# Opening the last block of an attention and mixture-of-experts kernel without GpSimd's drain

## The edit

The last block is opened with `no_gpsimd_drain=True`. With it the engines other than GpSimd still drain at the block's end, GpSimd does not, and the barrier that follows is made of semaphore instructions alone. The first block's opening is as it was, and so are all the bodies of both.

```diff
         rows_read = sem("rows_read")
         rows_known = sem("rows_known")
         planned = sem("planned")
-        block = ctx.enter_context(nc.Block())
+        block = ctx.enter_context(nc.Block(no_gpsimd_drain=True))
```

## The program it belongs to

```python
def _attn_ref(q, k, v):                       # q, k, v: (4, 8, 576, 64), block-causal mask
    scores = np.where(mask, scale * np.matmul(q, k.transpose(0, 1, 3, 2)), -1e9)
    ...
    return np.matmul(attn, v)

def _moe_ref(x, w1, w2, w3, w_out):           # x: (2304, 512), w1 and w2: (512, 1024)
    a = x @ w1
    b = x @ w2
    h = a * b @ w3
    return h @ w_out

def _moe2_ref(x, w_gate, w_noise, noise, w1, w2):   # 8 experts, w1[e]: (512, 1024), w2[e]: (1024, 512)
    noisy_logits = x @ w_gate + np.log1p(np.exp(x @ w_noise)) * noise
    # the two largest of 8 choose the experts, their softmax gives top2_w
    ...
            h = np.maximum(x[mask] @ w1[e], 0.0)
            out[mask] += top2_w[mask, k, None] * (h @ w2[e])
    return out
```

## Where the time went without the edit

| what | value |
| --- | --- |
| median of 3 runs | 1037.52 us |
| lowest and highest run | 1036.05 and 1040.57 us |
| the profiled execution's own time | 1038.99 us |
| its span | 1037.2 us |
| mean granted TensorE clock | 0.993 |
| TensorE (PE) busy | 1014.0 us, 98% of the span |
| VectorE, ScalarE, GpSimd busy | 444.2, 370.3, 530.3 us |

### Its profile

The page is one execution under the profiler, slowest core; times in us unless marked ns, Lnnn a source line. Parts: engine busy times, 40 slices in busy tenths (PEclk is TensorE's granted clock), DMA queues, the critical chain, the costliest instruction groups (busy, mean ns, idle before and its releaser), DMA issues.

```text
span 1037.2 us, 16723 instructions
## 1 busy us (share of the span) xinstructions
PE 1014.0 (98%) x5934; PEld 932.2 (90%) x5935; DVE 444.2 (43%) x935; ACT 370.3 (36%) x683; POOL 530.3 (51%) x416
## 2 busy tenths in 40 slices
PE   7999999999999999999999999999999999999996
PEld 5999999888989898989899998989898989898985
DVE  5788888774224242433325753222222323222221
ACT  6999889853213122222223413212120212121110
POOL 8689899530000202020202127978788887877742
PEclk8999999999999999999999999999999999999998
DMA  8787987393960101010402175362627172634303
GB/s 169 175 187 194 207 207 175 83 282 104 369 264 1 61 0 61 0 61 0 142 1 78 53 233 158 100 165 94 159 58 199 16 211 52 193 71 142 41 9 44
DMA packets 73986, 124.97 MB, mean 120 GB/s; under 512 B 13377, under 2 KB 30913, under 8 KB 73938
## 3 DMA queue, kind: packets, MB, share of 16 engines
q1 hardware_dynamic: 65218, 104.05, 34.4%
q0 software_dynamic: 8640, 20.00, 9.6%
q10 hardware_dynamic: 80, 0.29, 0.1%
HBM read 78.73 MB, written 36.67 MB: 111 GB/s over the span
## 4 chain that ended last, share of the span: by engine, by line
PE 74%; DVE 1%; issue 0%; POOLq 0%; ACT 0%; DVEq 0%
PE ps_turn L1714 13%; PE ps_x L1690 10%; PE ps_b L1690 10%; PE ps_x L1779 10%; PE ps_a L1761 9%; PE ps_b L1761 9%; PE ps_small L1714 8%; PE ps_a L1670 2%; PE ps_small L1662 1%; PE ps_turn L1652 1%; PE ps_small L1644 0%; POOLq L969 0%; PE ps_turn L1802 0%; PE ps_small L1645 0%; DVE y_tile L1455 0%
## 5 line engine op out<-in xcount | busy, mean ns | idle before, releaser
L1217 POOL DMA_INDIRECT expert_rows<-x_rows,slot_idx x36 | 41.7, 1157 | 306.1 <-DVE slot_idx L1590 296.9
L1274 POOL DMA_INDIRECT out<-y_tile,out_rows x40 | 63.2, 1580 | 75.5 <-DVE y_tile L1455 71.4
L1317 ACT CAST xT_high<-ps_a 128x512 fp32r<-128x512 f32 x40 | 23.3, 587 | 188.8 <-PE ps_a L1670 188.8
L1392 ACT COPY prod<-ps_a 128x384 f32<-128x384 f32 x48 | 23.0, 479 | 162.1 <-PE ps_b L1761 162.1
L1597 DVE TENSOR_TENSOR prod<-ps_b,prod 128x384 f32<-128x384 f32 x48 | 26.7, 557 | 123.9 <-ACT prod L1392 123.9
L1690 PE MATMUL ps_b<-xT_high,w_high 128*128 128x256 f32 (+3 forms) x256 | 77.5, 303 | 0.0
L1690 PE MATMUL ps_x<-xT_high,w_high 128*128 128x256 f32 (+3 forms) x256 | 76.9, 300 | 0.0
L1690 PE MATMUL ps_x<-xT_low,w_high 128*128 128x256 f32 (+3 forms) x256 | 76.8, 300 | 0.0
L1690 PE MATMUL ps_x<-xT_high,w_low 128*128 128x256 f32 (+3 forms) x256 | 76.8, 300 | 0.0
L1690 PE MATMUL ps_b<-xT_low,w_high 128*128 128x256 f32 (+3 forms) x256 | 76.8, 300 | 0.0
L1690 PE MATMUL ps_b<-xT_high,w_low 128*128 128x256 f32 (+3 forms) x256 | 76.8, 300 | 0.0
(11 more groups left out here) (272 smaller groups left out, 3008.8 us busy)
## 6 DMA issues: line engine op xcount, KB each, us to landing
spare<-e_w SPq DMA_DIRECT2D x16, 1024.0 KB, 15.3
w_raw<-e_w SPq DMA_DIRECT2D x16, 1024.0 KB, 7.4
expert_rows<-zeros SPq DMA_DIRECT2D x8, 1290.0 KB, 15.7
ex_rows<-expert_rows SPq DMA_DIRECT2D x40, 258.0 KB, 3.8
k_raw<-kT SPq DMA_DIRECT2D x31, 288.0 KB, 4.9
out<-zeros SPq DMA_DIRECT2D x11, 512.0 KB, 10.6
q_raw<-qT SPq DMA_DIRECT2D x16, 288.0 KB, 4.8
q_mix<-q_top SPq DMA_DIRECT2D x16, 288.0 KB, 3.9
```

The lines of the kernel that those rows point to most:

```text
L1217: nc.gpsimd.indirect_dma_start(out=rows_dram, out_offset=bass.IndirectOffsetOnAxis(ap=slot_idx[:, k, t:t + 1], axis=0), in_=x_rows[:, t, : ...
L1274: nc.gpsimd.indirect_dma_start(out=out, out_offset=bass.IndirectOffsetOnAxis(ap=out_rows[:, j:j + 1], axis=0), in_=y_tile[j][:], in_offset ...
L1317: nc.scalar.copy(xT_high[:, :, j * P:(j + 1) * P], ps_xT[j % XS][:].rearrange("p (c t) -> p c t", t=P)).then_inc(xhigh, 1)
L1392: nc.scalar.copy(prod[f % 2][:], ps_a[f % 2][:, 0:G]).then_inc(a_copied, 1)
```

## Measured

Change in run time: -0.3%.

The changed kernel takes 1035.06 us (median of 19 runs, 1032.57 to 1037.56); the kernel before takes 1037.75 us (median of 19 runs, 1035.35 to 1043.09). The ratio is 0.997, with a 95% interval of 0.9959 to 0.998, so the change is a gain of 0.3%, clear of noise. The forecast was 1034.6 us.

What follows compares the result with a forecast made beforehand. The prediction took TensorE to bound nearly all of the kernel, with the change touching only the end behind its last matmul. It summed 1037.5 - 2.9 = 1034.6 us, between 1032.0 and 1038.0.

Steps and rivals of the forecast that it cites:

- Which part of an 8.2 us row counts: Last block's end: of GpSimd's 8.21 us drain only the 2.9 us between SyncE's drain and GpSimd's drain end is saved.
- The stores must still land, and nobody else is late: Last block's end: SyncE must still await the DMAs, until 1033.8 us; all other engines are there before that.
- The fixed cost of 3 us: GpSimd's drain at the last block's end: about 3 us beginning once DMAs have landed, supported by the first block's 3.18 us.
- no gain at all: Program's end behind the last block: it waits for GpSimd all the same, time stays 1037.5 us; chance 1 in 5.
- one more slice of 26 us at a granted clock of 0.8: Clock slower in another slice, with GpSimd's wait back: adds some 6 us, giving 1043.5 us; slower end's chance 0.03.

## Looking back

### Why the prediction was right in its number and wrong in one of its reasons

**The main cause.** The kernel got faster because GpSimd's drain at the end of the last block was the last thing to reach the barrier, 3 us behind the landing of the last store. Leaving it out took these 3 us away and no more, as SyncE waits for that landing anyway. Putting the drain alone back into the changed kernel, with the barrier of semaphores kept, gave 1037.86 us, a ratio of 1.0003 (0.9991 to 1.0015) to the kernel before, and lengthened the stretch from the last store's issue to the end of the span from 5.3 to 8.2 us.

**Which part of an 8.2 us row counts: right.** The prediction did not book the drain's 8.21 us, only the 2.9 us between SyncE's drain at 1034.0 and the end of GpSimd's at 1036.9. From the start of the last store to the end of the span the kernel before had 8.3 us and the changed one 5.3: 3.0 us. Of these about 0.2 us came back outside the span: the time less the span was 1.83 us in the median before and 2.02 us after. It was 2.01 us too when only the first block was opened in the new way, and 2.02 us with the drain put back by hand, so it goes with the new kind of opening and not with the missing drain; which instruction takes it isn't in the profile, and the prediction had no term for it. The medians differ by 1037.75 - 1035.06 = 2.7 us, the forecast said 2.9. The 2.9 us were read directly from the two drains' rows, so this number was no luck.

**The stores must still land, and nobody else is late: right.** The prediction said that SyncE still waits for the last store and that nothing else arrives late. SyncE's last wait ended 4.9 us after the last store's start before (1033.8 - 1028.9) and 4.8 us after (1030.2 - 1025.4). The row of the store itself ends after 1.54 us. The Trainium skill, "Perfetto Trace Analysis", section "DMA Instruction — SWDGE (GPSIMD)", says that such a row ends when the descriptors are written, not when the data have moved; the trace agrees, with more than 3 us between the row's end (1030.5) and the end of SyncE's wait (1033.8).

**The fixed cost of 3 us: wrong.** The prediction took the first block's GpSimd drain, 3.18 us long, for a fixed cost that begins once the DMAs have landed, and added it to the landing: 1033.8 + 3.18 = 1037.0. The sum was met by chance: no drain of these kernels has such a fixed cost, and the 3.18 us and the 2.9 us have nothing to do with each other. This is the row of GpSimd's timeline at that place, in the kernel before:

```profile
221.28 3.07 POOL L335 TENSOR_TENSOR xT<-kept 64x448 f32<-64x448 f32 x3 [8.83 <-DMA kept<-inverses]
```

GpSimd's last three multiplications ran from 221.28 to 224.35 us, and the drain's row from 221.2 to 224.4. It measured a wait for GpSimd's own arithmetic, with less than 0.1 us left for the drain; no DMA of GpSimd's stands ahead of it. A second drain straight behind another one took 0.05 us (47 ns). The Trainium skill, "Perfetto Trace Analysis", section "Sequencer-only Instruction (DRAIN, etc)", says that such a row starts when the instruction's semaphores are satisfied and ends when its execution does; the trace fits this, and shows that the wait for older work of the engine is inside the row.

**What the 3 us are.** The cost goes with the DMAs that GpSimd has issued since its last drain, and about half of it comes behind the landing. First the whole cost, in drains that had no DMA to wait for:

| drain of GpSimd | DMAs since the last drain | duration without the wait for older work | per DMA |
| --- | --- | --- | --- |
| everything landed, at the end | 76 | 6.28 us | 83 ns |
| everything landed, ahead of the last five stores | 71 | 6.10 - 0.24 = 5.86 us | 83 ns |
| straight behind another drain | 0 | 0.05 us | |

The 76 are the 36 stores of token rows and the 40 accumulating stores, counted on the page of the kernel before; 71 leave out the last five:

```profile
L1217 POOL DMA_INDIRECT expert_rows<-x_rows,slot_idx x36 | 41.7, 1157 | 306.1 <-DVE slot_idx L1590 296.9
L1274 POOL DMA_INDIRECT out<-y_tile,out_rows x40 | 63.2, 1580 | 75.5 <-DVE y_tile L1455 71.4
```

The last of the 71 was issued 21 us ahead of its drain, at 976.8 us, so it had landed: in the kernel before, these stores took 4.9 us in the median to land, and 9.4 us at most. The 0.24 us are the last conversion of GpSimd (998.05 + 0.19 = 998.24), which ended after the drain's row had begun (998.0). Each row of the table is one execution. It isn't the time since the last drain that counts: with the first block's drain left out, so that no drain stood ahead of it in the whole program, the last drain took 8.20 us as before. About half of the work stands behind the landing: in the kernel before the drain ended 2.9 us after SyncE's own, and with a copy of 4 MB under way, which kept the last landing 18 us away, it still ended 3.0 us after it. With only 5 DMAs to cover, it ended 0.1 us after it. Of the 6.28 us, the other 6.28 - 2.9 = 3.4 us then ran beside the landing of 5 us and were hidden, if the work is the same in both kernels; this is worked out, no row shows them apart. This hidden part came into the open when GpSimd was made to wait for the landing first, which made the kernel slower, 1.0032 (1.0019 to 1.0045), with 11.3 us from the last store to the end instead of 8.3.

The strongest sign is that the drain need not be left out at all. One more drain was put into the 11 us that GpSimd has idle in the last stretch, and the drain of the block's end stayed: the kernel took 1034.84 us, ratio 0.9962 (0.9947 to 0.9978), with 5.3 us from the last store to the end.

**The rivals.** The prediction gave 1 in 5 to no gain at all, because what ends the program might wait for GpSimd all the same; the gain came, and only the 0.2 us above lie outside the span. It feared one more slice of 26 us at a granted clock of 0.8, as in the first and the last slice, for some 6 us. That slice didn't come: the clock stood at 0.9 or more in every slice but the first. The last slice of the kernel before was no example of slow work either: up to the end of TensorE's last matmul, from 1011.3 to 1027.4 us, its granted clock was 1.00, and it was 0.61 only from there to 1037.2, when TensorE had nothing left to do. Leaving only the first block's drain out changed nothing that can be told from noise, 0.9994 (0.9983 to 1.0005), since TensorE's drain there started at 245.3 us in the kernel before, 21 us after GpSimd's had ended.

**Open.** Whether the cost goes by the number of DMAs or by something that grows with it, like their descriptors or packets, wasn't separated: nearly all of them carry 128 rows. No run has a count between 5 and 71. What GpSimd does ahead of the landing and behind it isn't in the trace. With two drains in a row the timed runs lay at 1.0016 (1.0004 to 1.0029), while that kernel's trace shows the same 8.3 us tail; this small excess isn't explained.

### What to carry to other kernels

At a barrier, book for a drain only the time by which its end lies behind the next engine's arrival, here 2.9 of 8.2 us. Before a drain's row is used as a price elsewhere, check with the engine's timeline whether it holds work of the drain or a wait for older instructions. Where GpSimd issues many DMAs, either open the block without its drain, provided that another engine waits for every one of the semaphores, or drain once in idle time shortly before the last few, so that the final drain has little to cover. Don't let GpSimd wait for its stores ahead of its drain: here that brought 3 us into the open that had been hidden.

### What the runs showed of the hardware

- A GpSimd drain with all its DMAs landed took 6.28 us after 76 DMAs, 5.86 us after 71, and 0.05 us after none: 83 ns per DMA since the last drain. Some 3 us of the drain that covered 76 or 77 DMAs came behind the last landing, and 0.1 us of the one that covered 5.
- Kernels with at least one block opened without GpSimd's drain had 2.0 us between their time and their span, the others 1.83 to 1.86 us (medians of each kernel's runs; the kernel with the long copy has one run).
